# Top-k attention with a gated product behind it: the scores directly behind V's product, whole turns only, and another order of copying and normalising

### What is the reference?

```python
def attention(q, k, v):                  # 4 batches, 8 heads, 576 rows, 64 per head, fp32
    scores = (q @ k.T) / sqrt(64)
    kth = np.partition(scores, -32, axis=-1)[..., -32:-31]
    scores = np.where(scores >= kth, scores, -1e9)
    attn = np.exp(scores - scores.max(-1, keepdims=True))
    attn = attn / (attn.sum(-1, keepdims=True) + 1e-9)
    return attn @ v

x = attention(q, k, v).transpose(0, 2, 1, 3).reshape(2304, 512)
a = x @ w_a                              # 512 x 1536
b = x @ w_b
out = (a * b) @ w_out                    # 1536 x 512
```

### What does the change do?

TensorE: the first of the four blocks of a's product moves from between V's product and the scores to the others behind the scores. The turns of 64 rows are gone: the tails of two pairs of heads of q are loaded under each other into 128 rows and turned at once, and the last block of k is turned whole, with its lower 64 rows set to zero once at the start. ScalarE: the first half of the next scores is copied ahead of the first normalising, and the second half ahead of the second. VectorE: the reciprocal comes one operation later.

```diff
         ident = sb("ident", [P, P])
         k_rows = sb("k_rows", [P, 2, NB, 2, D])
         k_whole = sb("k_whole", [P, S])
-        q_rows = sb("q_rows", [P, QBUF, 2, 2, D])
+        q_rows = sb("q_rows", [P, QBUF, 2, D])
 
         k_t = sb("k_t", [P, KPAIRS, 2, S], fp32r)
         q_t = sb("q_t", [P, 2, 2, 6 * D], fp32r)
...
         s_qzero = sem("s_qzero")
         s_vpad = sem("s_vpad")
         s_keep = sem("s_keep")
+        s_kpad = sem("s_kpad")
         ld_k = [sem("ld_k0"), sem("ld_k1")]
         ld_q = [sem(f"ld_q{n}") for n in range(QBUF)]
         ld_v = [sem(f"ld_v{n}") for n in range(KB)]
...
 
             return 3 * (u + 1)
 
+        def q_loads(u):
+
+            return 16 * sum(len(UNITS[x][2]) for x in range(u % QBUF, u + 1, QBUF))
+
         def pairs_until(u):
             b, t, pairs, place = UNITS[u]
             return b * KB + max(pairs) + 1
...
                     return
                 b, t, pairs, place = UNITS[u]
                 wait(sp, qt_done, u - QBUF + 1)
-                head, w, heads = b * HEADS + 2 * pairs[0], TAIL if t == FULL else P, 2 * len(pairs)
-                sp.dma_start(q_rows[0:w, u % QBUF, 0:len(pairs), :, :].rearrange("p i h d -> p (i h) d"),
-                             q[head:head + heads, t * P:t * P + w, :].rearrange("h p d -> p h d")
-                             ).then_inc(ld_q[u % QBUF], 16)
+                w = P // len(pairs)
+                for i, p in enumerate(pairs):
+                    head = b * HEADS + 2 * p
+                    sp.dma_start(q_rows[i * w:(i + 1) * w, u % QBUF, :, :],
+                                 q[head:head + 2, t * P:t * P + w, :].rearrange("h p d -> p h d")
+                                 ).then_inc(ld_q[u % QBUF], 16)
 
             def load_v(b, p):
                 if b > 0:
...
                     pe.wait_ge(s_ready, 2 * min(PREP_SLOT[n] + 2, NU))
                 for to, a, z in keys_in_psum(n):
                     for b in range(a // P, -(-z // P)):
-                        w = min(P, S - b * P)
-                        last = tr(to[:, b * P - a:b * P - a + w], k_rows[0:w, n % 2, b, :, :], ident[0:w, 0:w])
+                        last = tr(to[:, b * P - a:(b + 1) * P - a], k_rows[:, n % 2, b, :, :], ident[:])
                 last.then_inc(kt_done, 1)
 
             def q_transposes(u):
                 if not unit(u):
                     return
-                wait(pe, ld_q[u % QBUF], 16 * (u // QBUF + 1))
+                wait(pe, ld_q[u % QBUF], q_loads(u))
                 wait(pe, q_copied, u)
                 wait(pe, s_ready, 2 * (u - 2) + 2)
-                w = TAIL if is_tail(u) else P
-                for at in range(0, P, w):
-                    last = mm(ps_q[:, at:at + w], q_rows[0:w, u % QBUF, at // w, :, :], ident[0:w, 0:w],
-                              is_transpose=True, start=(at == 0), stop=True, skip_group_check=True)
-                last.then_inc(qt_done, 1)
+                tr(ps_q, q_rows[:, u % QBUF, :, :], ident[:]).then_inc(qt_done, 1)
 
             def qk(u):
 
...
                 last.then_inc(o_done, 1)
 
             pe.wait_ge(s_ident, 2)
+            pe.wait_ge(s_kpad, 1)
             q_transposes(0)
             k_transposes(0)
             q_transposes(1)
...
             for s in range(FIRST, MOE_END):
                 n = s - MOE0
                 probs_v(s - 2)
-                columns_of(n, 0, (0,))
                 qk(s + 1)
                 if s == NU + 1:
                     output(n - 2)
-                columns_of(n, 0, (1, 2, 3)[:3 - len(late_blocks(n))])
+                columns_of(n, 0, (0, 1, 2, 3)[:4 - len(late_blocks(n))])
                 if s == NU:
                     output(n - 2)
                 wait(pe, xraw_done, min(s - 1, NU))
...
                     act.wait_ge(w_lo_done, WCH)
                 A.copy(y[:, g % 2, :], ps_y).then_inc(y_ready, 1)
 
-            act.dma_start(q_rows[:, 0, 0, :, :], q[0:2, 0:P, :].rearrange("h p d -> p h d")).then_inc(ld_q[0], 16)
+            act.dma_start(q_rows[:, 0, :, :], q[0:2, 0:P, :].rearrange("h p d -> p h d")).then_inc(ld_q[0], 16)
             copy_q(0)
             copy_k(0)
             copy_q(1)
...
                     x_out(s - 2)
                 if s < NU:
                     copy_ab(n - 1, 1)
-                normalise(s - 1, 0)
                 copy_scores(s + 1, 0)
                 weights(s, 1)
-                normalise(s - 1, 1)
+                normalise(s - 1, 0)
                 copy_scores(s + 1, 1)
                 weights(s, 2)
+                normalise(s - 1, 1)
                 copy_probs_t(s - 1, 0)
                 copy_probs_t(s - 1, 1)
                 mask_sign(s)
...
             V = nc.vector
             count = 1
 
+            V.memset(k_rows[TAIL:P, :, FULL, :, :], 0.0).then_inc(s_kpad, 1)
             V.memset(work[:], 0.0).then_inc(chain, 1)
             dve.wait_ge(chain, 1)
             for n in range(2):
...
                 take_out(s, 0, 1)
                 find(s, 1)
                 take_out(s, 1, 0)
+                take_out(s, 1, 1)
                 invert(s - 1)
-                take_out(s, 1, 1)
                 find(s, 2)
                 take_out(s, 2, 0)
                 take_out(s, 2, 1)
```

### What did one profiled run look like?

One profiled execution on the slowest core, in us unless ns is written; L12 is line 12 of the kernel. 1 busy time (PEld: TensorE's weight loads), 2 busy tenths in 40 slices (PEclk: granted clock), 3 DMA queues, 4 the chain that ended last, 5 costly groups with the idle time before them and its releaser, 6 DMA issues.

```text
span 835.0 us, 18438 instructions
## 1 busy us (share of the span) xinstructions
PE 789.6 (95%) x5960; PEld 685.5 (82%) x5960; DVE 745.8 (89%) x1602; ACT 659.1 (79%) x1614; POOL 507.4 (61%) x560
## 2 busy tenths in 40 slices
PE   5458899999999999999999999999999999999998
PEld 4347788888888888888888888888888888888987
DVE  6999999997999999999999999998999999999600
ACT  5788978878888888888888888887887888888732
POOL 2999976646555556665655555665655555555532
PEclk9997999999999999999999999999999999999999
DMA  6566764445554344444644343544463434343462
GB/s 165 155 183 207 221 191 118 124 128 150 158 153 128 126 128 123 120 135 132 174 134 136 120 135 112 144 135 133 127 182 119 129 125 128 126 133 114 150 224 82
DMA packets 117117, 119.16 MB, mean 143 GB/s; under 512 B 61728, under 2 KB 80160, under 8 KB 117024
## 3 DMA queue, kind: packets, MB, share of 16 engines
q1 hardware_dynamic: 116752, 117.92, 46.8%
q10 hardware_dynamic: 272, 0.07, 0.0%
HBM read 108.53 MB, written 9.44 MB: 141 GB/s over the span
## 4 chain that ended last, share of the span: by engine, by line
PE 80%; DVE 11%; ACT 3%; issue 3%; POOL 1%; DMA 1%; SPq 0%; ACTq 0%; POOLq 0%
PE ps L586 34%; PE ps L618 17%; PE ps L555 9%; PE ps L537 8%; PE ps L521 7%; DVE work L990 5%; DVE best L973 5%; PE ps L597 2%; DVE keep L1005 1%; ACT scores L737 1%; PE ps L497 1%; PE ps L486 1%; ACT scores L700 1%; DMA x_scratch<-k_t 1%; POOL scores L899 1%
## 5 line engine op out<-in xcount | busy, mean ns | idle before, releaser
L973 DVE MAX8 best<-work 128x8 f32<-128x576 f32 x432 | 307.0, 758 | 0.0
L899 POOL TENSOR_TENSOR scores<-scores,keep 128x576 f32<-128x576 f32 x144 | 207.1, 1444 | 28.0 <-ACT keep L713 26.7
L990 DVE MATCH_REPLACE8 work<-best,work 128x576 f32<-128x576 f32 x288 | 215.0, 753 | 0.0
L586 PE MATMUL ps<-w_hi,x_hi 128*128 128x384 f32 x576 | 209.9, 364 | 4.6 <-issue 2.3
L586 PE MATMUL ps<-w_hi,x_lo 128*128 128x384 f32 x576 | 194.8, 338 | 0.0
L906 POOL TENSOR_TENSOR ab<-ab 128x384 f32<-128x384 f32 x72 | 73.2, 1017 | 158.0 <-ACT ab L771 158.0
L586 PE MATMUL ps<-w_lo,x_hi 128*128 128x384 f32 x432 | 146.3, 339 | 0.0
L745 ACT COPY probs_t<-ps 128x512 f32<-128x512 f32 x144 | 81.7, 588 | 69.6 <-PE ps L537 69.4
L586 PEld LDWEIGHTS ps<-w_hi,x_hi 128*128 128x128 f32 x576 | 108.2, 188 | 30.8 <-issue 24.4
L722 ACT ACTIVATE scores<-scores,neg 128x576 f32<-128x576 f32 x144 | 114.5, 823 | 8.8 <-POOL scores L899 8.5
L737 ACT ACTIVATE scores<-scores,inverse 128x576 f32<-128x576 f32 x144 | 114.6, 798 | 1.3 <-DVE inverse L1000 1.2
(11 more groups left out here) (63 smaller groups left out, 1360.1 us busy)
## 6 DMA issues: line engine op xcount, KB each, us to landing
wo_lo<-x_scratch SPq DMA_DIRECT2D x69, 768.0 KB, 4.6
wb_lo<-x_scratch SPq DMA_DIRECT2D x70, 384.0 KB, 4.2
stage<-in_w SPq DMA_DIRECT2D x36, 256.0 KB, 3.0
x_scratch<-k_t SPq DMA_DIRECT2D x18, 256.0 KB, 2.6
q_rows<-in_q SPq DMA_DIRECT2D x71, 64.0 KB, 3.7
k_rows<-in_k SPq DMA_DIRECT2D x32, 128.0 KB, 4.7
v_rows<-in_v SPq DMA_DIRECT2D x32, 128.0 KB, 2.5
out<-stage SPq DMA_DIRECT2D x16, 256.0 KB, 4.2
```

The source lines that it names most:

```text
L586: last = mm(ps_ab[which], x[:, g % 2, kb, :], w, start=(kb == 0 and m == 0), stop=(kb == KB - 1 and m == 2))
L899: V.tensor_tensor(row, row, keep[:, j, :], ALU.add).then_inc(mask_done, 1)
L973: ins = V.max(best[:, u % 2, j, 8 * r:8 * r + 8], src)
L990: V.match_replace(out=work[:, j, :], in_to_replace=best[:, u % 2, j, 8 * r:8 * r + 8], in_values=src, imm_value=NEG).then_inc(chain, 1)
```

### What were the times without the change?

| | |
|---|---|
| time, median of 3 runs (lowest to highest) | 837.31 us (837.10 to 837.36) |
| profiled execution: time, span | 837.49 us, 835.0 us |
| TensorE matmul busy | 789.6 us (95%) |
| VectorE busy | 745.8 us (89%) |
| ScalarE busy | 659.1 us (79%) |
| GpSimd busy | 507.4 us (61%) |
| chain that ended last, by engine | PE 80%, DVE 11%, ACT 3%, issue 3% |

### What was predicted before the run?

The prediction took the kernel to be bound by TensorE, with VectorE close behind where the change acts. Its terms, 12 + 3.5 + 1 - 2.5 = 14 us saved, gave 823.5 us, range 817.5 to 831.

### What happened to the run time?

New time over old: 0.9772, so faster.

The kernel after takes 818.0 us (median; 817.8 to 818.56) against 837.2 us for the kernel before, measured beside it: 19.2 us less, ratio 0.9772 with a 95% interval of 0.9759 to 0.9786. The prediction was 823.5 us with a range of 817.5 to 831, so the measured time lies inside it, 0.5 us from its lower end.

The account below looks back on a forecast made before the run.

Parts of the forecast that it names:

- The break of 0.20 us in each step: On TensorE, a's first block between V's product and the scores: 0.73 us alone, 0.53 in a run, so 0.20 us saved.
- 60 such steps, 12 us: On TensorE, about 60 steps have both products and are paced by TensorE, so the lost break saves 12 us in all.
- ScalarE's order, 1 us: Last score copy before last normalising saves TensorE small waits at steps where a group starts, 1 us or so in all.
- The turns of 64 rows, 3 to 4 us: On TensorE, whole turns save 0.36 us in each of eight tail units and 0.1 in each of a dozen key preparations.
- VectorE takes back 2 to 3 us: In plain steps only about 0.2 us separate VectorE from TensorE, so VectorE was let take back 2 to 3 us.
- The sum: Over the whole kernel, 12 + 3.5 + 1 - 2.5 = 14 us saved, giving 823.5 us, range 817.5 to 831.
- The way to a slower time: Later normalising delays the scores' second turn 0.3 us in 60 steps; direct switch costs as both did: 842 us; slower: 0.05.

### Why was the prediction right, and where it was short?

A step here is the time from one product with V to the next. A plain step is one with whole units alone, in which no group of 128 tokens starts and no key is turned; a group start is one in which the first chunk of a new group begins.

**The main cause.** The kernel went from 837.2 to 818.0 us because TensorE, which paces the steps, lost one change of kind of matmul in every step, and because ScalarE's new order let that gain through at the steps where TensorE had been waiting. With only TensorE's old order put back the kernel took 833.8 us. The two are not a sum: TensorE's order alone gave 8.7 us (828.3 beside 837.0), ScalarE's alone nothing (837.64 us beside 837.02), and ScalarE's on top of TensorE's order and the whole turns 8.3 us (826.3 to 818.0). The whole turns gave the 2 us between 828.3 and 826.3.

**The break of 0.20 us in each step: right.** The prediction read from the chain that three matmuls of a's product took 0.73 us alone and were worth 0.53 us in a run. After the change plain steps take 10.15 us instead of 10.36, and the scores take 0.99 us in the chain where they took 1.00. V's product runs in 128*64 form, the scores in 64*128 and the weight products in 128*128; before, a step went V, a, scores, a, and now V, scores, a; the output product and b's, also 128*128, come behind, and then V's product again. The Trainium skill, page "TensorEngine Tiling (Array Packing)", section "Key Properties", has it that a change of tiling mode drains TensorE; by that rule one drain of four is gone. The trace agrees: the weight loads sat idle at each such change, before for 0.17 us between V's product and a's and 0.25 us between a's and the scores, now for 0.17 us once between V's product and the scores, and the step became 0.2 us shorter.

**60 such steps, 12 us: right as a count, too high for that part of the change.** All 59 steps between units 10 and 69 became at least 0.19 us shorter, but TensorE's order alone, in the kernel before, gave 8.7 us. At steps where a group starts (10.67 us before, 10.68 with that order alone) TensorE comes to the turns of the probabilities sooner, as fewer blocks of a stand ahead of them, and waits for the second score copy, as it does behind key preparations: it can't gain by coming sooner still. At the steps behind a key preparation ScalarE has no idle time before its score copies and comes to them late from copying the keys. The prediction counted every such step as one that TensorE paces.

**ScalarE's order, 1 us: the step that failed.** The prediction saw that the last score copy gates the first turn and the last normalising only the second, but it took the worth of that from the small waits on show, and not from the steps that were longer than a plain one. Taking the new order back cost 8.3 us. In the trace of before a group start took 10.67 us against 10.36 for a plain step, although it has fewer matmuls ahead of the turns; the row in front of the turns was an idle 0.34 us put down to "issue", 0.11 us behind the end of the score copy (421.66 and 421.77 us). With both orders the step takes 10.18 us: 0.2 us for the break and 0.3 us for this wait. With ScalarE's old order it takes 10.68 us again, so without the new order the step keeps neither. Eleven group starts became shorter by 0.48 to 0.63 us in place of 0.2 (the two longest of these also turn a tail of q), and the plain steps behind a key preparation also need the new order for their 0.2 us. Why ScalarE's order alone is worth nothing: with a's first block ahead of the scores ScalarE sits idle for 0.50 us before the first score copy, the last normalising ends that much later, and TensorE waits for it inside the turns. The group start then takes 10.77 us, 0.1 us more than before.

**The turns of 64 rows, 3 to 4 us: right in sum, by luck in part.** With them put back the kernel took 821.7 us, 3.7 us more. A tail turn of q was worth 0.36 us, as predicted, but only in two of the eight steps that have one: four have a key preparation as well, and the two together were worth 0.30 to 0.32 us, and two are group starts, where 0.11 to 0.12 us showed. A key preparation alone was worth 0.24 us or so (0.1 predicted), and some of that came back in the step behind it. The prediction had priced each turn by itself; its errors made up for each other.

**VectorE takes back 2 to 3 us: wrong.** It took back nothing that shows. Its work in a plain step is 10.14 us, and TensorE's step is 10.15: the two just fit, and the chain through the plain steps is of matmuls alone. Its waits for the guarded sums, 28.2 us in 600 us before, are 13.8 us in 580 after: they were slack made by TensorE's longer steps. The prediction took the 0.2 us between the two engines for too little room; the new step fits into it. The later reciprocal has no part in it: with the old place the kernel took 817.5 us.

**The sum: inside the range in part by luck.** Predicted: 12 us for the break, 3.5 for the turns, 1 for ScalarE's order, less 2.5 for VectorE, 14 us in all. Measured between units 10 and 69, one part added after another: TensorE's order 9.1, whole turns (with the later reciprocal) 2.4, ScalarE's order 7.9, in all 19.35 us; the stretches in front and behind change little (the time as a whole fell by 19.2 us). The shares depend on the order in which the parts are added, the sum doesn't. Two terms were too high by some 4 us together and two too low by some 9, so the gain was 5 us larger than forecast, and the time came out 0.5 us from the lower end of a range 13.5 us wide.

**The way to a slower time: out.** It let the later normalising hold up the second turn by 0.3 us in 60 steps, and the change from V's product to the scores cost as much as two. The first is small: from 180 to 780 us TensorE's loads waited for a normalising 5 times, 1.0 us in all, against 14 times and 3.9 us with TensorE's old order put back. The second didn't happen, as the scores keep their 0.99 us. The figure given for this way, 842 us, is not the sum of its parts either: 18 us more, nothing from the break and 3.5 us less for the turns give about 852.

What stays open: the steps are now at the work of two engines at once, 10.14 us of VectorE and 10.15 of TensorE. Whether a further cut in TensorE alone would show at all was not tried.

### What carries over to other kernels?

Count the changes between kinds of matmul (tiling form) in a step of TensorE, and group the calls so that each kind is entered once; here one entry fewer was worth 0.20 us in a step of 10.36. Before pricing such a cut, list the steps that are longer than the plain one and look for what ends last before their next piece: a cut in front of that wait is worth nothing until what is waited for comes sooner too. Parts of a change that only pay together are found by running each alone and each undone, and not by adding up waits.

### What did the runs show of the hardware that was not expected?

The weight loads don't sit idle equally long at every change of form: it was 0.25 us at the entry into V's product (128*64 behind 128*128) and into the scores from a's product (64*128 behind 128*128), but 0.17 us into the scores straight from V's product. The matmuls of the scores didn't show the difference: they take 1.00 us in the chain behind a's product and 0.99 us behind V's. A turn of 64 rows (form 64*128 among turns of 128*128) also costs behind itself: a whole turn of q takes 0.11 us in the chain behind whole turns of k and 0.26 us behind one of 64 rows, and the output product takes 2.09 us behind a whole turn and 2.29 us behind narrow ones.
